# Retention attention, routed network and squared-ReLU network in one kernel: where the keys are scaled

## What was changed

The scaling of k moves from GpSimd to ScalarE. GpSimd did it as one multiplication of 128x512, with the factors of the eight heads broadcast over 64 columns; ScalarE does eight activations of 128x64 for each tile, each with its head's factor as a per-partition scale. In ScalarE's order tile t+2 is scaled during tile t, behind the eviction of the transposed keys of tile t+1. GpSimd zeroes its eight pad rows in one go at the start and is left with the indirect DMAs. TensorE's wait counts eight increments for each tile.

```diff
 # gpsimd
-            def scale_k(t):
-                pool.wait_ge(k_loaded[t % IN_RING], loaded(t))
-                if t == 0:
-                    pool.wait_ge(decay_loaded, 16)
-                if t >= RING:
-                    pool.wait_ge(o_done, t - RING + 1)
-                pool.tensor_tensor(
-                    k_s[t % RING][:].rearrange("p (h d) -> p h d", h=HEADS),
-                    qkv[t % IN_RING][:, 1, :].rearrange("p (h d) -> p h d", h=HEADS),
-                    decay_sb[:, t % PAIR, 1, :].unsqueeze(2).broadcast_to([P, HEADS, HD]), ALU.mult).then_inc(k_scaled, 1)
-
-            for t in range(TILES):
-                scale_k(t)
-                if t >= 3:
-                    scatter(t - 3)
-                if 0 < t <= EXPERTS:
-                    pool.memset(pad_rows[:, t - 1, 0:DIM], 0.0).then_inc(pads_zeroed, 1)
+            for d in range(EXPERTS):
+                pool.memset(pad_rows[:, d, 0:DIM], 0.0).then_inc(pads_zeroed, 1)
+            for t in range(TILES - 3):
+                scatter(t)
             for t in range(TILES - 3, TILES):
                 scatter(t)
 # scalar
+            def scale_k(t):
+                act.wait_ge(k_loaded[t % IN_RING], loaded(t))
+                if t >= RING:
+                    act.wait_ge(o_done, t - RING + 1)
+                for h in range(HEADS):
+                    head = slice(h * HD, (h + 1) * HD)
+                    act.activation(k_s[t % RING][:, head], qkv[t % IN_RING][:, 1, head], ACT.Copy,
+                                   scale=decay_sb[:, t % PAIR, 1, h:h + 1]).then_inc(k_scaled, 1)
+
             act.wait_ge(decay_loaded, 16)
-            for n in range(SPREADS):
+            for n in range(3):
+                spread_decay(n)
+            scale_k(0)
+            for n in range(3, SPREADS):
                 spread_decay(n)
             keys_t(0)
+            scale_k(1)
             act.wait_ge(zeroed, ZEROED)
             for t in range(TILES):
                 if t > 0:
                     x_rows(t - 1)
                 if t + 1 < TILES:
                     keys_t(t + 1)
+                if t + 2 < TILES:
+                    scale_k(t + 2)
                 i = t % PAIR + (t // PAIR - (PAIRS - 2)) * KF
 # tensor, transpose_k(t)
-                pe.wait_ge(k_scaled, t + 1)
+                pe.wait_ge(k_scaled, HEADS * (t + 1))
```

## What the kernel has to compute

```python
# q, k, v: (8 batches, 8 heads, 576 positions, 64)
scores = scale * q @ k^T                      # scale = 1/8
gamma  = 1 - 2.0 ** (-5 - arange(8))          # one for each head
ret    = scores * where(rel >= 0, gamma ** rel, 0)   # rel = position of q - position of k
x      = ret @ v                              # as rows: 4608 tokens x 512
# routed: logits = x @ w_gate + modality_bias[modality_id]; e = argmax
x      = gate * (relu(x @ w1[e]) @ w2[e])     # 8 experts, 512 -> 1024 -> 512
h      = relu(x @ w_in)                       # 512 -> 2048
out    = (h * h) @ w_out                      # 2048 -> 512
```

## The kernel as it stood

| what | value |
|---|---|
| median, lowest, highest of 3 runs | 1527.28, 1527.09, 1528.81 us |
| the profiled execution's own time | 1527.57 us |
| its span in the profile | 1526.0 us |
| busy over the span: PE, PEld, DVE, ACT, POOL | 1493.1, 1247.9, 614.5, 433.7, 120.8 us |
| of the 40 us from 80 to 120: PE, DVE, ACT, POOL busy | 38.50, 32.57, 16.96, 12.35 us |
| GpSimd's multiplication of k, 36 of them | 37.8 us, mean 1049 ns |
| last state matmul with scaled keys begins | 239.4 us |

### One profiled run, no edit

How to read it: one execution, slowest core, us unless ns; L and a number is a source line. 1 busy time by engine, 2 the same in 40 slices (tenths; PEclk the granted TensorE clock), 3 DMA queues, 4 the chain that set the end, 5 groups by cost and what they waited for, 6 DMA issues and landing times.

```text
span 1526.0 us, 24960 instructions
## 1 busy us (share of the span) xinstructions
PE 1493.1 (98%) x8553; PEld 1247.9 (82%) x8554; DVE 614.5 (40%) x1308; ACT 433.7 (28%) x805; POOL 120.8 (8%) x134
## 2 busy tenths in 40 slices
PE   8999998999999999998999999999999999999999
PEld 7888886788888888887888888888888888888887
DVE  6888897442224422222543232322323232232322
ACT  4344443321112211121432232222223222222322
POOL 3323321010000000000000000000000000000000
PEclk9999999999999999999999999999999999999999
DMA  9788662641111111112311010010101001010000
GB/s 194 186 201 197 159 140 110 211 152 48 42 42 42 42 42 48 42 51 75 125 42 56 0 55 0 19 36 0 55 0 55 0 18 37 0 55 0 27 0 27
DMA packets 151289, 100.33 MB, mean 66 GB/s; under 512 B 117084, under 2 KB 125440, under 8 KB 151232
## 3 DMA queue, kind: packets, MB, share of 16 engines
q1 hardware_dynamic: 142416, 71.77, 18.1%
q0 software_dynamic: 7952, 27.68, 4.9%
q10 hardware_dynamic: 864, 0.14, 0.1%
HBM read 68.71 MB, written 30.85 MB: 65 GB/s over the span
## 4 chain that ended last, share of the span: by engine, by line
PE 91%; DVE 6%; issue 1%; DMA 1%; SPq 1%; ACT 0%; POOL 0%; POOLq 0%; DVEq 0%; ACTq 0%
PE bank L1071 87%; DVE scores_sb L838 3%; PE bank L1253 2%; DVE q_t L731 1%; PE bank L1224 1%; PE bank L1302 1%; DVE place8m L818 0%; SPq L353 0%; DVE onehot L808 0%; PE bank L1080 0%; DVE first L803 0%; DMA y_in<-y_rows 0%; DMA y_rows<-y_sb,meta 0%; DVE place L816 0%; DVE base L819 0%
## 5 line engine op out<-in xcount | busy, mean ns | idle before, releaser
L1071 PE MATMUL bank<-x2t_h,w2nd 128*128 128x512 f32 x1152 | 376.7, 389 | 1.2 <-DVE x2t_l L1032 1.2
L1071 PE MATMUL bank<-w2nd,sq_h 128*128 128x512 f32 x1152 | 357.2, 391 | 0.0
L1039 DVE TENSOR_TENSOR sq<-relu 128x512 f32<-128x512 f32 x144 | 99.7, 692 | 519.1 <-ACT relu L694 519.1
L1071 PEld LDWEIGHTS bank<-x2t_h,w2nd 128*128 128x128 f32 x1152 | 216.2, 188 | 46.4 <-issue 1.4
L1071 PEld LDWEIGHTS bank<-w2nd,sq_h 128*128 128x128 f32 x1152 | 214.3, 188 | 46.2 <-issue 2.5
L694 ACT ACTIVATE relu<-bank 128x512 f32<-128x512 f32 x144 | 86.2, 598 | 551.4 <-PE bank L1071 551.4
L1071 PE MATMUL bank<-w2nd,sq_l 128*128 128x512 f32 x576 | 224.4, 390 | 0.0
L1071 PE MATMUL bank<-x2t_l,w2nd 128*128 128x512 f32 x576 | 224.1, 389 | 0.0
L1071 PEld LDWEIGHTS bank<-w2nd,sq_l 128*128 128x128 f32 x576 | 108.1, 188 | 22.8
L1071 PEld LDWEIGHTS bank<-x2t_l,w2nd 128*128 128x128 f32 x576 | 108.1, 188 | 22.3
L1071 PE MATMUL bank<-w_h,xt_h 128*128 128x512 f32 x296 | 119.4, 403 | 2.5 <-DVE xt_l L880 2.5
(11 more groups left out here) (156 smaller groups left out, 1666.4 us busy)
## 6 DMA issues: line engine op xcount, KB each, us to landing
x_in<-x_sorted SPq DMA_DIRECT2D x37, 260.0 KB, 2.7
y_in<-y_rows SPq DMA_DIRECT2D x36, 256.0 KB, 3.8
out<-out_sb SPq DMA_DIRECT2D x36, 256.0 KB, 2.1
qkv<-in_k SPq DMA_DIRECT2D x32, 256.0 KB, 3.2
qkv<-in_q SPq DMA_DIRECT2D x32, 256.0 KB, 4.2
qkv<-in_v SPq DMA_DIRECT2D x32, 256.0 KB
w_raw<-in_moe_w POOLq DMA_DIRECT2D x4, 2048.0 KB, 11.3
w_raw<-in_moe_w SPq DMA_DIRECT2D x16, 256.0 KB
```

Source lines behind the costliest of these rows:

```text
L1039: dve.tensor_tensor(sq[:, c % 2, :], relu2[:, c % 2, :], relu2[:, c % 2, :], ALU.mult).then_inc(sq_ready, 1)
L1071: return nc.tensor.matmul(*args, skip_group_check=True, **kw)
```

## On the chip

New time over old: 1.0019, so close to no change.

With the keys scaled on ScalarE the kernel took 1531.27 us, median of 12 runs (1528.40 to 1533.77), and the kernel before 1528.69 us, median of 12 (1527.09 to 1529.87): a ratio of 1.0019, 95% interval 1.0010 to 1.0028, slower by 1.5 to 4.3 us. The kernel before is 1.4 us slower over these 12 runs than the median of its first three (1527.28 us), from which the prediction started. The profiled execution of the changed kernel has a span of 1531.4 us and took 1532.95 us; of the 5.4 us between its span and that of before, 3.7 lie ahead of the last gate logits of the attention and 1.7 behind them, where the code is the same.

The account below looks back on a forecast made before the run. The prediction took a TensorE-VectorE loop of 6.76 us a tile to bound the attention. Its sum: 1527.3 - 1.4 (tiles without state) + 0.4 (start) = 1526.3 us, between 1524.6 and 1528.8.

Parts of the forecast that it names:

- What bounds the attention: Ordinary attention tile, 6.76 us: a TensorE-VectorE loop, gate logits waiting 0.24 us; GpSimd's multiplication and ScalarE outside it.
- The contention with GpSimd's multiplication: VectorE's 128x8 L803 lasts 1.85 us, not 0.22, ending with GpSimd's multiplication; ordinary tiles turn the 1.6 us won into idle.
- The gain at the tiles without state: Tiles 9, 18 and 27, where VectorE comes late: 0.3, 0.55 and 0.55 us back, -1.4 us in all.
- The cost of an activation: ScalarE, eight 128x64 a tile: 0.2 to 0.3 us each, 1.6 to 2.4 together, within its wait for the outputs.
- the way to 1541 us: Activations of 0.55 us overrun ScalarE's 3.61 us gap; 33 tiles lose 0.4 us each; slower in all had 0.09.
- The start: Tile 0 and setup: x evicted about a microsecond late, pad rows zeroed beside VectorE's setup; +0.4 us once.
- the late eviction of x in tile 0: ScalarE's gap in tile 0 is only 0.84 us, so x comes about a microsecond late; part of the +0.4 us.

## Review

### Why the prediction was wrong

The prediction was 1526.3 us, a gain of 1.4 us from VectorE against a loss of 0.4 us at the start. The changed kernel took 1531.27 us against 1528.69 for the kernel before, a ratio of 1.0019 (1.0010 to 1.0028). Of the 5.0 us between forecast and measurement, 1.4 us is no matter of the change: the forecast started from 1527.3 us, the median of three runs, and twelve runs of the same kernel gave 1528.69. The other 3.6 us are a loss of 2.6 us where a gain of 1.0 was forecast.

**The main cause of the slower time is not the scaling of k but the eight memsets that the change put at GpSimd's start.** They run from 2.93 to 6.71 us, just when VectorE sets up its constants; a conversion of 128x44 on VectorE lasted 3.74 us in place of 0.19 and the 128x128 copy behind it 3.71 in place of 0.22, the first copy of the decay factors came 1.43 us late, and TensorE stood idle from 7.04 to 8.49 us. With the keys on ScalarE and the memsets spread behind the scatters from 30 us on, the kernel took 1529.54 us, a ratio of 1.0001 (0.9992 to 1.0010): 1.7 us of the 2.6 us lost came back, and what is left can't be told from zero. With the memsets first and the keys still on GpSimd it took 1532.03 us, a ratio of 1.0025 (1.0014 to 1.0036), so the loss was there without the scaling on ScalarE. By the Trainium skill, "GPSIMD Engine Reference", Specifications, GpSimd shares its SBUF interfaces with VectorE and contends with VectorE operations that run in a 2-port mode or have two SBUF inputs. The trace agrees for an operation with two SBUF inputs beside GpSimd's multiplication, 1.85 us against 0.22 for 128x8; the conversion and the copy have one input, and whether they ran in such a mode no run here shows.

Step by step:

- **What bounds the attention: right.** The loop of masks, scaled q and routing base with gate logits, outputs and scores stayed at 6.76 us a tile, with the same 0.24 us wait for the base, and neither ScalarE nor GpSimd entered it. What VectorE won became idle time ahead of the masks, 2.07 us in place of 0.38.
- **The contention with GpSimd's multiplication: right in kind.** That it holds a small operation of VectorE was foreseen; the 128x8 operation that took 1.85 us beside it takes 0.22 now, and in ordinary tiles that gave no time back, as foreseen.
- **The gain at the tiles without state: foreseen at 1.4 us, measured 0.48.** At tile 9 the round fell by 0.33 us (6.00 to 5.67), as foreseen. At tiles 18 and 27 it fell by only 0.07 and 0.08, from 6.23 us, where 0.55 each was counted. The change put the eight activations ahead of ScalarE's weight piece; VectorE waits for that piece, 1.57 us in tile 18, and only then does the routing arithmetic that precedes its masks. The prediction looked at ScalarE's slot up to the eviction of x and not at who waits for the piece inside it. With the piece put ahead of the activations both rounds took 5.67 us, and 0.94 us came back.
- **The cost of an activation: near.** It was estimated at 0.2 to 0.3 us, 1.6 to 2.4 us for eight; one lasts 335 ns, more than estimated, and eight take 2.00 us, since they overlap (0.24 us from start to start, worked out from these two). They fit ahead of the eviction of x with 1.77 us to spare in an ordinary tile, so the way to 1541 us, with 0.55 us each, did not come about. The Trainium skill, "ScalarE: Activation LUTs", What ACT_TABLE_LOAD costs, gives 186 ns, 93 more for a per-partition pointer operand and 0.833 ns for each element, with an overlap of 93 ns; an estimate from it is 332 ns for one and 239 from start to start. The trace agrees, with 335 ns and about 238.
- **The start: foreseen at 0.4 us, measured 4.19 in the first pair of traces (by the masks of tile 2) and 4.53 in the second. This is the step that failed.** One term of 0.4 us stood for two things, the late eviction of x in tile 0 and the memsets beside VectorE's setup. The eviction alone costs all of it: in two runs with the memsets late, first scores to masks of tile 2 took 12.76 and 12.75 us, against 12.31 in both traces of the kernel before, so 0.45 us. The memsets thus had no price of their own. They cost 1.43 us directly, although rows of the kernel before showed an operation of VectorE held until GpSimd's work ended, 1.85 us in place of 0.22, and that should have priced eight memsets in a row.
- **TensorE's rate at the start: not in the prediction.** The remaining 2.3 us are TensorE at about half its rate for longer: from start to start, the first scores take 2.00 us in place of 1.09, the next eight transpositions 1.77 in place of 0.94 and eight more 1.55 in place of 0.96, together 2.33 us more. By difference it is 4.19 - 1.43 - 0.45 = 2.31 us. Its clock has two levels, 1.2 and 2.4 GHz, and durations that about double fit the lower one. The granted clock of the profile reads 1.00 in both kernels over this stretch and doesn't show it, so the clock is named here from the durations alone. With six transpositions put into TensorE's idle time from 7 to 8.5 us of the changed kernel, the first scores took 1.16 us and the masks of tile 2 came 2.80 us earlier, in one trace.

How much of the 2.3 us belongs to the change is open. The moment of the full rate scatters at the same work: the kernel with the memsets late reached it before 8.8 us in two traces and about 14 us in a third, taken on another chip, which moved the masks of tile 2 by 2.1 us. The changed kernel showed the late rise in both of its traces, about 17 us, and so did the one trace of it with ScalarE's weight piece put ahead of the activations. The kernel with the keys on GpSimd and the memsets first had a longer idle time in TensorE, 2.32 us, and reached the full rate in both traces between 12.2 and 12.9 us, just ahead of its first scores. So an idle TensorE does not always bring the rise as late as 17 us, and one trace with the gap filled doesn't prove that filling prevents it.

The sum of what the traces tie to the change, 1.43 us for the memsets, 0.45 for the late x and 0.48 won at the tiles without state, 1.43 + 0.45 - 0.48 = 1.4 us, lies just under the measured interval of 1.5 to 4.3 us, and with the 2.3 us in full it is 3.7. The rest of the program, whose code did not change, took 1274.5 to 1279.7 us over eleven traces, so one pair of times says little about an effect of this size.

### What to carry to other kernels

Small work that is moved to "a free moment" of GpSimd has to be set against what VectorE does in that moment: here 3.8 us of memsets at the start cost 1.43 us, while taking 36 multiplications off the same engine gave 0.48 (1.4 us once ScalarE's weight piece no longer stood behind the activations), as nearly all of them ran where VectorE had slack. When an operation is put into a gap of an engine that works in order, look not only at whether it fits but at what it now stands in front of, and who waits for that. And where a wait names several semaphores, check the releaser that the profile prints against the other one: here it printed ScalarE, and VectorE was the late one.

### What the runs showed of the hardware beyond that

- GpSimd's hold on VectorE lasted over a row of operations: a conversion of 128x44 begun at 3.01 us, 0.1 us after the first of eight memsets, ended at 6.75 us, just after the last (6.71), and the copy behind it at 6.82. No operation of VectorE ended in between.
- Before the change, VectorE's 128x8 operation at 134.39 us began 0.77 us ahead of GpSimd's multiplication (135.16 us), during its indirect DMA, and ended only with the multiplication. Beside an indirect DMA with no multiplication behind it, at 241.52 us, it took 0.22 us. What holds it in that first 0.77 us stays open.
- TensorE's rate came up between about 8.7 and 14 us in three traces of one program, two from one chip and the latest from another, whose TensorE work was the same up to the earliest of these moments. The Trainium skill, "TensorE: Matmul & The Clock Gate", What's actually happening, states that the point varies from run to run by half a microsecond to either side, as the chip's watch on activity runs free of the kernel's start. The traces agree that it varies, but by about 5 us, and the measurement decides.

The lines of the kernel before for the second point:

```profile
135.16 1.05 POOL L494 TENSOR_TENSOR k_s<-qkv,decay_sb 128x512 f32<-128x512 f32 x1
...
241.25 1.01 POOL L485 DMA_INDIRECT x_sorted<-x_row,place_i  x1 [4.67 <-DVE logits L796]
241.52 0.22 DVE L803 SCALAR_TENSOR_TENSOR first<-logits,top,down 128x8 f32<-128x8 f32 x1
```
